# Gate of a fused attention and mixture-of-experts kernel: finished tiles worked inside the last attention groups, and other work placed inside the first up product

## The edit

The ring of four split buffers and the loops over it are gone: every token tile has a split buffer of its own, cut out of buffers that are idle at that time. The high splits (ACT) of finished tiles stand in attention groups 16 to 23, the low splits in groups 17 to 24 on DVE and in 22 and 23 on POOL. The scale of x is folded into the normalisation of the second batch. The turned tiles have four PSUM areas and four copies instead of two; PE turns tiles 0 and 1 ahead of the last but one attend, and turns tiles 2 to 5 and forms the logits of 0 and 1 ahead of the last. Measuring and high-splitting the first w1 stand a little earlier, its low split later (one quarter behind the token search, where two quarters of w2 were measured). Three quarters of w2 are measured behind the routing tables; the turn and spread of its powers, and the turn of the second slot's rows, are placed between the column blocks of the first up product.

```diff
-        RING = 2 * B
-        x_split = [carve(DM).bitcast(F16) for _ in range(RING)]
+        late_x = [carve(DM).bitcast(F16) for _ in range(3)]
...
+        x_split = [x2_split[:], rows[0], rows[1], *(a[:].rearrange("p c t -> p (c t)") for a in xT), x2[:].bitcast(F16),
+                   y_sb[:].bitcast(F16), *(y_pair[1][:, n, :].bitcast(F16) for n in range(2)), *late_x]
+        xg = [h[:, n] for h in (h_hi, h_lo) for n in range(2)]
...
-        G_ps = PT_ps[:].rearrange("p a b -> p (a b)")[:, 0:NT * 2 * E].rearrange("p (t e) -> p t e", e=2 * E)
-        XT_ps2 = [S_ps[0][:, n, :].bitcast(F16).rearrange("p (c t) -> p c t", t=P) for n in range(2)]
+        G_ps = SO_ps[:, 1, 0:NT * 2 * E].rearrange("p (t e) -> p t e", e=2 * E)
+        XT_ps2 = [S_ps[b][:, n, :].bitcast(F16).rearrange("p (c t) -> p c t", t=P) for b in range(2) for n in range(2)]
...
-        W1_AT = [9, 12, 15, 18]
+        W1_AT = [9, 11, 13, 16]
         TURN_AT, SPREAD_AT = [3, W1_AT[-1] + 1], [4, W1_AT[-1] + 2]
...
+        HI_FIRST = 16
+        HI_AT = {HI_FIRST: [0], 17: [1], 18: [2, 3], 19: [4], 20: [5], 22: [6, 7], 23: [8, 9]}
+        LO_AT = [{22: [6], 23: [8, 10]}, {17: [0], 18: [1], 19: [2], 20: [3], 21: [4], 22: [5], 23: [7], 24: [9, 11]}]
+        def lo_of(t):
+            for eng in range(2):
+                done = [n for k in sorted(LO_AT[eng]) for n in LO_AT[eng][k]]
+                if t in done:
+                    return eng, done.index(t) + 1
+        def x_of(t):
+            b, i = t // NI, t % NI
+            return x_sb[:, PB * b:PB * b + PB, i, :]
+        def normalised(t):
+            b, i = t // NI, t % NI
+            return (PB * (b + 1) - 1) * GROUPS + i // 2 + 1
...
-            gate_tiles(sp, store_x)
+            for t in range(NT):
+                eng, count = lo_of(t)
+                sp.wait_ge(xl_ready[eng], count)
+                sp.dma_start(xs[t * P:(t + 1) * P, :], x_split[t]).then_inc(xs_stored, 16)
...
+            def split_lo_x(t):
+                pool.wait_ge(xh_ready, t + 1)
+                pool.tensor_tensor(x_split[t][:, DM:2 * DM].rearrange("p (j n) -> p j n", j=PB), x_of(t),
+                                   x_split[t][:, 0:DM].rearrange("p (j n) -> p j n", j=PB), ALU.subtract)\
+                    .then_inc(xl_ready[0], 1)
             pool.wait_ge(v_sinks_in, 16 * 8)
             probs_low(0)
             pieces = [(p, n) for p in range(1, PAIRS) for n in range(3)]
-            for k in range(ALL - 1):
-                probs_low(k + 1)
+            for k in range(ALL):
+                if k + 1 < ALL:
+                    probs_low(k + 1)
                 if k < len(pieces):
                     split_v(*pieces[k])
+                for t in LO_AT[0].get(k, []):
+                    split_lo_x(t)
...
+            def turn_x(t):
+                eng, count = lo_of(t)
+                pe.wait_ge(xl_ready[eng], count)
+                if t >= 4:
+                    pe.wait_ge(xg_copied[t % 2], (t - 4) // 2 + 1)
+                else:
+                    pe.wait_ge(merged, ALL - 1 + t // 2)
+                turn_split(XT_ps2[t % 4], x_split[t]).then_inc(xg_turned, 1)
+            def gate_logits(t):
+                pe.wait_ge(xg_copied[t % 2], t // 2 + 1)
+                logit = G_ps[:, t, :]
+                for c in range(DC):
+                    pe.matmul(logit, xg[t % 4][:, c, :], wg_s[:, 0, c, :], start=(c == 0), stop=False)
+                    pe.matmul(logit, xg[t % 4][:, c, :], wg_s[:, 1, c, :], start=False, stop=False)
+                    last = pe.matmul(logit, xg[t % 4][:, DC + c, :], wg_s[:, 0, c, :], start=False, stop=(c == DC - 1))
+                last.then_inc(gated, 1)
...
+                if k == ALL - 3:
+                    turn_x(0)
+                    turn_x(1)
+                if k == ALL - 2:
+                    gate_logits(0)
+                    turn_x(2)
+                    gate_logits(1)
+                    turn_x(3)
+                    turn_x(4)
+                    turn_x(5)
+            for t in range(6, NT):
+                gate_logits(t - 4)
+                turn_x(t)
+            for t in range(NT - 4, NT):
+                gate_logits(t)
...
+            def turn_second():
+                pe.wait_ge(gathered[1], 16)
+                turn_split(XT_ps[1], rows[1]).then_inc(turned, 1)
+            def turn_w2_tops():
+                turn_tops(3).then_inc(top_turned, 1)
+            def spread_w2_powers():
+                spread_powers(3).then_inc(powers_spread, 1)
+            def up(n, parity, ring, done, lo_ready, first, between={}):
                 for f in range(FC):
+                    if f in between:
+                        between[f]()
...
-                for r in range(2):
-                    with pe.If(e % 2 == r):
-                        up(s, parity, r, h_done, h_lo_ready, first)
                 if first:
-                    pe.wait_ge(gathered[1], 16)
-                    turn_split(XT_ps[1], rows[1]).then_inc(turned, 1)
+                    up(0, 0, 0, h_done, h_lo_ready, True, {2: turn_second, 3: turn_w2_tops, 5: spread_w2_powers})
...
-            turn_tops(3).then_inc(top_turned, 1)
-            spread_powers(3).then_inc(powers_spread, 1)
-            up_slot(0, 0, expert_of(pe, 0), True)
+            up_slot(0, 0, 0, True)
...
+            def split_hi_x(t):
+                act.wait_ge(x_ready, normalised(t))
+                act.activation(x_split[t][:, 0:DM].rearrange("p (j n) -> p j n", j=PB), x_of(t), ACT.Copy,
+                               scale=one(X_SCALE) if t < NI else 1.0).then_inc(xh_ready, 1)
+            def copy_gate(t):
+                act.wait_ge(xg_turned, t + 1)
+                if t >= 4:
+                    act.wait_ge(gated, t - 3)
+                act.activation(xg[t % 4], XT_ps2[t % 4], ACT.Copy).then_inc(xg_copied[1], 1)
...
+                if k == ALL - 2:
+                    copy_gate(1)
+                if k == ALL - 1:
+                    copy_gate(3)
+                    copy_gate(5)
+                if k == HI_FIRST:
+                    act.wait_ge(x_scale_ready, 1)
+                for t in HI_AT.get(k, []):
+                    split_hi_x(t)
...
+                if k == SPREAD_AT[1] + 1:
                     act.wait_ge(w_scaled[0], 1)
...
+                if k > SPREAD_AT[1] and k < ALL - 2:
+                    split_hi_part(0, 0, w1_first, k - SPREAD_AT[1] - 1)
+                    if k == ALL - 3:
+                        split_hi_part(0, 0, w1_first, PARTS - 1)
+            split_hi_x(NT - 2)
+            split_hi_x(NT - 1)
+            for t in range(7, NT, 2):
+                copy_gate(t)
...
             copy_xT(0, 0)
+            copy_xT(1, 1)
             split_hi(1, 0, w2_first)
             hidden(0, 0)
-            copy_xT(1, 1)
             copy_xT(2, 0)
...
+                small_steps.add(dve.tensor_tensor(x_unscale[:], v_scale[:, 1:2], one(TMP), ALU.mult))
...
-                                  1e-9, v_scale[:, p // PB:p // PB + 1], ALU.add,
+                                  1e-9, (v_scale[:, 0:1] if p < PB else x_unscale[:]), ALU.add,
...
+            def copy_gate(t):
+                dve.wait_ge(xg_turned, t + 1)
+                if t >= 4:
+                    dve.wait_ge(gated, t - 3)
+                dve.tensor_copy(xg[t % 4], XT_ps2[t % 4]).then_inc(xg_copied[0], 1)
+            def split_lo_x(t):
+                dve.wait_ge(xh_ready, t + 1)
+                dve.scalar_tensor_tensor(x_split[t][:, DM:2 * DM].rearrange("p (j n) -> p j n", j=PB), x_of(t),
+                                         one(X_SCALE) if t < NI else 1.0, x_split[t][:, 0:DM].rearrange("p (j n) -> p j n", j=PB),
+                                         ALU.mult, ALU.subtract).then_inc(xl_ready[1], 1)
...
+                if k == ALL - 2:
+                    copy_gate(0)
+                if k == ALL - 1:
+                    copy_gate(2)
+                    copy_gate(4)
+                for t in LO_AT[1].get(k, []):
+                    split_lo_x(t)
...
-                if k >= ALL - 2:
-                    split_lo(0, 0, 0, [k - (ALL - 2)])
             normalise(ALL - 1)
+            copy_gate(6)
+            for t in LO_AT[1][ALL]:
+                split_lo_x(t)
+            copy_gate(8)
+            copy_gate(10)
+            split_lo(0, 0, 0, [0])
             measure_first(1, 0)
...
-            split_lo(0, 0, 0, range(2, PARTS))
+            split_lo(0, 0, 0, [1, 2])
...
-            measure_first(1, 1)
-            measure_first(1, 2)
+            split_lo(0, 0, 0, [3])
...
-            measure_first(1, 3)
+            for n in range(1, PARTS):
+                measure_first(1, n)
             send_tops(3, w_part[:, 0, :], w_part[:, 1, :])
             dve.wait_ge(top_turned, 2)
             powers_of_row()
```

More of the change, by code:

```diff
@@ L127, in build @@
         v_scale = sb("v_scale", [P, B], F32)
+        x_unscale = sb("x_unscale", [P, 1], F32)
         tops = sb("tops", [P, 4, 2], F32)
```

(59 more changed lines are left out.)

## The computation

```python
keep = is_sink | in_window                      # 4 sinks, window 128
a = softmax(where(keep, scale * q @ k.T, -1e9)) # per head
x = (a @ v) -> (1536, 512)
...
logits = x @ w_gate
noise_scale = np.log1p(np.exp(x @ w_noise))
noisy_logits = logits + noise_scale * noise
top2 = two largest of noisy_logits per token; top2_w = softmax of them
out[token] += top2_w * (relu(x @ w1[e]) @ w2[e])     # its two experts
...
h = x @ w_in
g = h * (1.0 / (1.0 + np.exp(-h)))
return g @ w_out
```

## The kernel as it stood

| what | value |
|---|---|
| median of 3 runs | 809.93 us (808.54 to 824.67) |
| profiled execution, its own time | 808.52 us |
| its span | 806.8 us |
| PE busy | 713.9 us, 88% |
| DVE busy | 513.9 us, 64% |
| ACT busy | 332.7 us, 41% |
| POOL busy | 158.5 us, 20% |

### One profiled run, no edit

How to read it: one execution, slowest core, us unless ns; L and a number is a source line. 1 busy time by engine, 2 the same in 40 slices (tenths; PEclk the granted TensorE clock), 3 DMA queues, 4 the chain that set the end, 5 groups by cost and what they waited for, 6 DMA issues and landing times.

```text
span 806.8 us, 22231 instructions
## 1 busy us (share of the span) xinstructions
PE 713.9 (88%) x8166; PEld 527.1 (65%) x8167; DVE 513.9 (64%) x925; ACT 332.7 (41%) x566; POOL 158.5 (20%) x219
## 2 busy tenths in 40 slices
PE   5888987623999999999999999649999999999998
PEld 4666665522767677777777777337767776777775
DVE  6589887678478774848485878476777642333332
ACT  3566765532245442525334444334343533222221
POOL 2366774001101111101111011142112100000000
PEclk7699996555999999999999999959999999999999
DMA  9934112241344452444445254434011100000001
GB/s 184 229 92 106 41 53 80 105 157 40 120 158 144 156 196 104 147 164 143 156 143 169 78 220 141 160 104 159 26 52 41 38 2 1 24 16 26 27 27 40
DMA packets 69151, 82.06 MB, mean 102 GB/s; under 512 B 42672, under 2 KB 42672, under 8 KB 69104
## 3 DMA queue, kind: packets, MB, share of 16 engines
q1 hardware_dynamic: 57776, 59.51, 24.2%
q0 software_dynamic: 4400, 14.42, 6.2%
q10 hardware_dynamic: 6928, 7.49, 2.7%
HBM read 65.95 MB, written 15.47 MB: 101 GB/s over the span
## 4 chain that ended last, share of the span: by engine, by line
PE 29%; DVE 26%; ACT 13%; issue 11%; DMA 7%; DVEq 5%; ACTq 4%; POOL 3%; SPq 3%; POOLq 0%
DVE w_abs L1304 9%; DMA y_sorted<-y_sb 5%; ACT w_ring L969 4%; DVE w_ring L1333 3%; PE S_ps L790 2%; PE S_ps L792 2%; PE S_ps L791 2%; SPq L402 2%; DVEq L359 2%; POOL w_ring L506 2%; ACTq L355 2%; ACT x2T L945 2%; PE PT_ps L805 2%; PE PT_ps L803 2%; PE O_ps L803 2%
## 5 line engine op out<-in xcount | busy, mean ns | idle before, releaser
L790 PE MATMUL S_ps<-xT,w_ring 128*128 128x128 f16 x832 | 144.8, 222 | 2.9 <-DVE xT L1601 2.1
L791 PE MATMUL S_ps<-xT,w_ring 128*128 128x128 f16 x832 | 144.7, 222 | 0.0
L792 PE MATMUL S_ps<-xT,w_ring 128*128 128x128 f16 x832 | 144.6, 222 | 0.0
L790 PE MATMUL SO_ps<-xT,w_ring 128*128 128x128 f16 x832 | 140.7, 219 | 4.2 <-ACT xT L1066 1.8
L791 PE MATMUL SO_ps<-xT,w_ring 128*128 128x128 f16 x832 | 140.7, 219 | 0.0
L792 PE MATMUL SO_ps<-xT,w_ring 128*128 128x128 f16 x832 | 140.7, 219 | 0.0
L969 ACT ACTIVATE w_ring<-stages,w_scale 128x1024 f32 (+1 forms) x80 | 85.5, 1137 | 103.3 <-DVE w_scale L1318 65.3
L1333 DVE SCALAR_TENSOR_TENSOR w_ring<-stages,w_scale,w_ring 128x1024 f32 (+1 forms) x80 | 97.6, 1279 | 5.6 <-ACT w_ring L969 4.5
L1304 DVE TENSOR_REDUCE w_abs<-stages 128x1 f32<-128x4096 f32 x18 | 79.5, 4419 | 18.2 <-issue 18.2
L790 PEld LDWEIGHTS S_ps<-xT,w_ring 128*128 128x128 f16 x832 | 82.9, 100 | 7.5 <-issue 2.5
L790 PEld LDWEIGHTS SO_ps<-xT,w_ring 128*128 128x128 f16 x832 | 81.4, 98 | 8.5 <-issue 4.7
(11 more groups left out here) (269 smaller groups left out, 1294.7 us busy)
## 6 DMA issues: line engine op xcount, KB each, us to landing
stages<-in_moe_w SPq DMA_DIRECT2D x14, 2048.0 KB, 9.3
y_sorted<-y_sb ACTq DMA_DIRECT2D x28, 256.0 KB, 7.1
stages<-in_moe_w SPq DMA_DIRECT2D x8, 512.0 KB, 3.6
stages<-in_moe_w_in SPq DMA_DIRECT2D x2, 2048.0 KB
stages<-in_moe_w_out SPq DMA_DIRECT2D x2, 2048.0 KB, 9.5
x2T<-in_q SPq DMA_DIRECT2D x16, 192.0 KB, 3.8
x2T<-in_k SPq DMA_DIRECT2D x16, 192.0 KB, 3.9
stages<-in_v SPq DMA_DIRECT2D x16, 192.0 KB, 4.6
```

The costliest lines, as they stand in the source:

```text
L790: pe.matmul(h, w_hi_c, xT[parity][:, c, :], start=(c == 0), stop=False)
L791: pe.matmul(h, w_hi_c, xT[parity][:, DC + c, :], start=False, stop=False)
L792: last = pe.matmul(h, w1_v2[:, ring, 1, c, f * P:(f + 1) * P], xT[parity][:, c, :], start=False, stop=(c == DC - 1))
```

## Timing with the edit

New time over old: 0.976, so faster.

The changed kernel takes 790.45 us (median of 4 executions, lowest 789.39), the kernel before, run beside it, 808.54 us at its lowest. The ratio is 0.976, with a 95% interval of 0.974 to 0.979: 2.4% faster, about 19 us where the forecast had 10.5 and a range down to 793.0 us.

The account below looks back on a forecast made before the run. Hand-over between ACT, DVE and PE was taken to bound the gate, and PE everything behind it. Gate and groups 8 us (10 less 2), plus 1 and 1.5, made 10.5 us saved: 799.4 us, range 793.0 to 805.5.

Parts of the forecast that it names:

- The gate costs gaps, not PE work: Gate after the last attention group: a tile costs PE 1.4 us, comes every 1.8; closing gaps saves 10 us.
- What PE has left takes 14.7 us: After the last probability turn: PE's remaining gate work, 12 x 1.4 less 2 x 1.05 us, besides one attend of about 2.
- Two us lost in the attention groups: Attention groups: six low splits of 0.76 us added to a nearly full DVE take 2 us off the saving.
- One us from the routing tables: Behind the gate: one part of w1's split replaces two measured parts of w2, 1 us less.
- 1.5 us from an earlier first up product: First up product, earlier behind the third measured part, turn and spread of powers, starts about 1.5 us sooner.
- The strongest way to slower: Last seven attention groups: PE waits 1.5 us each, load stretches gathers; 13 us cost against 10 saved, about 813 us.

## Looking back

### Why the prediction missed the size and held the direction

The forecast was 799.4 us, 10.5 us faster, in a range of 793.0 to 805.5; the changed kernel took 790.45 us, below the range. Three errors make up the difference of about 9 us: the gate brought 6.9 us more than forecast, a start nobody had in the sum 5.5 more, and everything behind the gate 3.7 less (1.2 lost where 2.5 were forecast). Without the early start the time would have been about 796 us (an estimate: 790.45 and 5.5), inside the range, by two errors that partly cancel.

The main cause of the 19 us is the gate's stretch, from the last normalisation to the reading of its logits: 24.4 us before, 6.9 us after. Two things act in it. Tiles that are already split, each in a buffer of its own, with four PSUM areas, take away the hand-over that set a pace of 1.85 us a tile; and a PE kept full gets its clock back, from 0.50 (1.2 GHz) to 1.00 (2.4 GHz). With PE's whole gate left behind the last attention group, but splits and buffers as in the change, the stretch was 10.6 us, all twelve tiles in less time than their 12 x 1.4 = 16.8 us of PE work at half clock. The old kernel with its gaps filled by idle matmuls had the clock at 1.00 from 150 us on and still needed 21.8 us: the clock without the buffers is worth 2.6 us. The buffers without the clock were not run, nor the early splits without the buffers. The Trainium skill, "TensorE: Matmul & The Clock Gate", What's actually happening, says that the default state is throttled and that activity releases it; these traces agree, with 0.50 in the old gate, whose PE had gaps, and 1.00 where PE had been kept full.

- **The gate costs gaps, not PE work: right.** The reading of 1.4 us of PE in a pace of 1.85 us pointed to hand-over, and removing it was most of the gain.
- **What PE has left takes 14.7 us: the step that failed.** The sum put every turn and logit at the cost seen at clock 0.50: from the end of the last turn of probabilities 2 us for an attend, 14.7 us of turns and logits and 1.5 us for the last copy, 18.2 us in all, with the gate's end at 159.7 us. In the changed kernel it was 11.2 us (137.0 to 148.2), and the logits were read at 149.2; with the 5.5 us of the early start added that is 154.7 on the old scale, still 5 us earlier. The costs were read from a stretch whose low clock was itself a result of the gaps that the change closes: of six turns most took 0.46 us instead of 1.05. So the gate and groups were forecast at 8 us and brought 17.5 less 2.6, that is 14.9 us.
- **Two us lost in the attention groups: about right in size.** From the first to the last normalisation it is 111.6 us before and 114.2 after, 2.6 more. The forecast gave DVE's low splits as the reason; with PE's gate work left behind the groups 1.4 of it remained (113.0 us), and 1.2 came with the turns that the last attends wait for. It counted six low splits on DVE in the groups; there are seven, and three copies of turned tiles, while two quarters of w1's split left them.
- **One us from the routing tables, 1.5 us from an earlier first up product: wrong sign.** The product starts 10.9 us behind the token search instead of 9.9. The load of the next expert's w1 (2 MB) is now issued at 169.1 us, beside the first row gather, which takes 6.8 us instead of 3.8; the forecast named this and took it for small. The turn of w2's powers then stands behind the second gather in PE's order, DVE idles 6.8 us for it, and PE stands at 200 to 210 us. With only the tail put back in its old order the kernel took 787.0 us, and with the reordered tail but the load held back until two gathers had landed 786.9 us, both some 3 us below the change's 790.45 (ratios 0.973 and 0.973 against 0.976, with intervals that overlap). With the load held back the product did start 7.8 us behind the search, 2.1 sooner than in the old order and near the 2.5 forecast, but the kernel was no faster than with the old tail: the step that did not carry is from there to the end.
- **Not in the sum at all: 5.5 us at the start.** The change declares one tensor of 4 bytes a partition, ahead of most others. The kernel before with that line and nothing else took 803.7 us, a ratio of 0.993 (0.991 to 0.996), and its first attention group was normalised at 28.4 us instead of 33.6; with the line moved behind all tensors the changed kernel was back at 33.6 us. That is the place of the tensors in SBUF, seen in the loads into them, not the gate.
- **The strongest way to slower, every one of the last groups held back by the ordered work, with slow gathers, for 13 us:** the groups lost 2.6 us and the first gather 3.0.

Added up from the profiles: 5.5 - 2.6 + 17.5 - 1.0, and 0.2 lost later, is 19.2 us.

### What to carry to other kernels

A cost read in a gappy stretch at half clock isn't the cost in the stretch that closes the gaps: work out both sums, at 0.50 and at 1.00, and ask whether PE will be full. Before an early load is pushed later, look at what small, latency-bound transfer it will then run beside; a wait for that transfer ahead of a load with slack was worth some 3 us here. And when a change adds or resizes a buffer, compare the two traces up to the first line that it moved: a lead there belongs to the placement and can be had, or lost, alone.

### What was not expected of the hardware

- Four bytes more a partition ahead of the load targets made v's 192 KB loads land in 3.7 to 3.9 us (five profiles) instead of 4.5 to 4.6 (three), 5 us of a start whose chain is DMA issues and loads. Those of q, which are declared ahead of it and don't move, took 3.7 to 3.9 us against 3.8 to 4.2. Which property of the address does it wasn't tried. These loads write rows of 256 bytes (64 floats a head). The Trainium skill, "DMA: Bandwidth & Descriptors", How a descriptor splits into AXI transactions, states that a descriptor that does not start on a 256-byte boundary fetches the bytes before its start too, which costs beats; what moved here is where the loads write, and whether that is what acts no run shows.
- The clock did not follow the busy share. In the old gate PE was busy 4.2 of 5 us (150 to 155) at 0.50; with the gaps filled it was full from 144.0 to 147.2 us at a mean of 0.56, and then, with gaps again, busy 3.3 of 5 us (150 to 155) at 1.00. That doubled clock, in a chain with two-deep buffers, gave only 2.6 us of 24.4.
- A 2 MB load beside one indirect gather of 128 rows took the gather from 3.8 to 6.8 us.
- POOL's copy of 128 token numbers ahead of that gather took 1.17 us where DVE split a quarter of w1 beside it, 0.19 us where DVE measured w2 instead (four profiles each).
- The first all-reduce of POOL runs some 6 us after DVE has finished what it reduces (196.6 to 202.7 us in the changed kernel), in all eight profiles, and DVE idles 6.5 us for it; the second and third follow within 0.4 us. Its cause is open.
